# Agent attention with a PReLU feed-forward layer: four sign-spreading products placed between pieces of key scores

### What is the reference?

```python
# B, N, C = 2, 12480, 128; 49 agents; d_ff = 2048; fp32
def sm(a, b):
    s = scale * (a @ b.transpose(0, 2, 1))
    s = s - s.max(-1, keepdims=True)
    e = np.exp(s)
    return e / (e.sum(-1, keepdims=True) + 1e-09)
agent_v = sm(agents, k) @ v          # 49 agents look at all keys
x = sm(q, agents) @ agent_v          # every query looks at the agents
h = x.reshape(B * N, C) @ w_in       # 24960 x 2048
g = np.maximum(h, 0.0) + alpha * np.minimum(h, 0.0)
out = g @ w_out
```

### What does the change do?

The four products that spread the signs leave their places behind the last piece of scores and stand one each behind the scores of the fifth, sixth, seventh and eighth piece. They go to PSUM banks 4 to 7 instead of 0 to 3. ScalarE copies each behind the save of the same piece. The waits of the products for the last saves go, a wait for all four copies is put ahead of linear_weights (which writes bank 4), and the first tail scores of the second batch, which write bank 0, wait for the last save instead of the sign copies.

```diff
+        SIGN_BANK, FIRST_SIGNS = 4, 5
...
             def spread_signs(f):
-                pe.matmul(ps[:, f, :].rearrange("p (t c) -> p t c", c=128), ones_h[:, :], sign_diag[:, 4 * f:4 * f + 4, :],
+                pe.matmul(ps[:, SIGN_BANK + f, :].rearrange("p (t c) -> p t c", c=128), ones_h[:, :],
+                          sign_diag[:, 4 * f:4 * f + 4, :],
                           start=True, stop=True).then_inc(signs_out, 1)
...
             for m in range(1, FULL + 1):
                 first_scores(m)
-
-            pe.wait_ge(signs, 1)
-            pe.wait_ge(k_saved, FULL)
-            spread_signs(0)
-            spread_signs(1)
+                if FIRST_SIGNS <= m < FIRST_SIGNS + 4:
+                    pe.wait_ge(signs, 1)
+                    spread_signs(m - FIRST_SIGNS)
+
+            pe.wait_ge(signs_saved, 4)
             pe.wait_ge(in_wT, 16)
             linear_weights(range(0, 6))
             key_max_rows(0, K_BANK)
-            pe.wait_ge(k_saved, FULL + 1)
-            spread_signs(2)
-            spread_signs(3)
             key_max_everywhere(0, K_BANK)
...
-            pe.wait_ge(signs_saved, 4)
+            pe.wait_ge(k_saved, FULL + 1)
             tail_scores(1, 0)
...
             for m in range(FULL + 1):
                 act.wait_ge(k_scored, m + 1)
                 save_wide(0, m, SMALL if m == 0 else 2 * ((m - 1) % 2))
-            for f in range(4):
-                act.wait_ge(signs_out, f + 1)
-                act.activation(sign_diag[:, 4 * f:4 * f + 4, :], ps[:, f, :].rearrange("p (t c) -> p t c", c=128),
-                               ACT.Copy).then_inc(signs_saved, 1)
+                if FIRST_SIGNS <= m < FIRST_SIGNS + 4:
+                    f = m - FIRST_SIGNS
+                    act.wait_ge(signs_out, f + 1)
+                    act.activation(sign_diag[:, 4 * f:4 * f + 4, :],
+                                   ps[:, SIGN_BANK + f, :].rearrange("p (t c) -> p t c", c=128),
+                                   ACT.Copy).then_inc(signs_saved, 1)
```

### What does the profiler show before the change?

One profiled execution on the slowest core, in us unless ns is written; L12 is line 12 of the kernel. 1 busy time (PEld: TensorE's weight loads), 2 busy tenths in 40 slices (PEclk: granted clock), 3 DMA queues, 4 the chain that ended last, 5 costly groups with the idle time before them and its releaser, 6 DMA issues.

```text
span 880.0 us, 15168 instructions
## 1 busy us (share of the span) xinstructions
PE 872.7 (99%) x5392; PEld 440.6 (50%) x5392; DVE 658.1 (75%) x976; ACT 517.5 (59%) x721; POOL 70.8 (8%) x95
## 2 busy tenths in 40 slices
PE   9999999999999999999999999999999999999998
PEld 9854555555544545444444444444444444444445
DVE  4788788777878687787777777777777777777754
ACT  2556667666565556555666556565665665665553
POOL 4722111211000000000000000000000000000000
PEclk9999999999999999999999999999999999999999
DMA  9943222222222331121112112111111121111110
GB/s 353 364 156 104 63 65 88 81 63 84 85 88 88 110 127 38 39 53 46 38 39 64 37 42 61 39 40 58 40 51 46 40 63 36 42 60 35 30 36 22
DMA packets 60429, 66.26 MB, mean 75 GB/s; under 512 B 36416, under 2 KB 41952, under 8 KB 59360
## 3 DMA queue, kind: packets, MB, share of 16 engines
q1 hardware_dynamic: 59952, 65.51, 23.9%
q10 hardware_dynamic: 432, 0.16, 0.1%
HBM read 41.60 MB, written 12.78 MB: 62 GB/s over the span
## 4 chain that ended last, share of the span: by engine, by line
PE 96%; DVE 2%; DMA 1%; SPq 1%; ACT 0%; issue 0%; DVEq 0%; ACTq 0%
PE ps L726 58%; PE ps L696 20%; PE ps L717 8%; PE ps L516 2%; PE ps L661 1%; PE ps L591 1%; PE ps L583 1%; PE ps L742 1%; PE ps L871 1%; DVE r_lo L1413 1%; SPq L368 1%; PE ps L621 1%; DMA kv_s<-kT 0%; DVE k_top L1260 0%; PE ps L692 0%; PE ps L641 0%
## 5 line engine op out<-in xcount | busy, mean ns | idle before, releaser
L1413 DVE SCALAR_TENSOR_TENSOR r_lo<-ps,r_hi 128x1024 f16<-128x1024 f32 (+1 forms) x392 | 455.1, 1212 | 177.0 <-ACT r_hi L1135 177.0
L1135 ACT ACTIVATE r_hi<-ps 128x1024 f16<-128x1024 f32 (+1 forms) x392 | 373.3, 1019 | 177.8 <-PE ps L717 170.6
L726 PE MATMUL ps<-r_hi,w_hi 128*128 128x512 f16 (+1 forms) x784 | 241.3, 381 | 0.0
L726 PE MATMUL ps<-r_hi,w_lo 128*128 128x512 f16 (+1 forms) x784 | 237.8, 381 | 0.0
L726 PE MATMUL ps<-r_lo,w_hi 128*128 128x512 f16 (+1 forms) x784 | 237.1, 380 | 0.0
L696 PE MATMUL ps<-PT,M_a 128*128 128x512 f16 x768 | 214.3, 381 | 0.4 <-issue 0.4
L726 PEld LDWEIGHTS ps<-r_lo,w_hi 128*128 128x128 f16 x784 | 76.6, 98 | 84.3
L726 PEld LDWEIGHTS ps<-r_hi,w_hi 128*128 128x128 f16 x784 | 76.4, 98 | 81.6 <-issue 3.0
L696 PEld LDWEIGHTS ps<-PT,M_a 128*128 128x128 f16 x768 | 63.2, 98 | 107.9 <-issue 51.9
L726 PEld LDWEIGHTS ps<-r_hi,w_lo 128*128 128x128 f16 x784 | 71.4, 98 | 72.2
L1142 ACT ACTIVATE y<-ps,out_unscale 128x512 f32<-128x512 f32 x48 | 33.0, 687 | 95.6 <-PE ps L726 95.6
(11 more groups left out here) (169 smaller groups left out, 638.1 us busy)
## 6 DMA issues: line engine op xcount, KB each, us to landing
q_s<-qT SPq DMA_DIRECT2D x48, 256.0 KB, 2.7
out<-y SPq DMA_DIRECT2D x48, 256.0 KB, 2.0
kv_s<-kT SPq DMA_DIRECT2D x23, 512.0 KB, 4.1
kv_s<-vP SPq DMA_DIRECT2D x12, 514.5 KB, 8.1
kv_s<-vS SPq DMA_DIRECT2D x6, 1028.5 KB, 6.0
PR<-PT SPq DMA_DIRECT2D x147, 32.0 KB, 1.8
PT<-stack SPq DMA_TRANSPOSE x196, 2.3
w_lin<-w_out SPq DMA_DIRECT2D x1, 1024.0 KB, 11.3
```

Source lines behind the costliest of these rows:

```text
L726: mm = pe.matmul(ps[:, OUT, 0:wide], w[:, 2 * p + u, :], r[:, p, u, 0:wide], start=(p == 0 and u == 0 and k == 0), stop=(p == PAIRS - 1 an ...
L1135: act.activation(r_hi[:, p, :, 0:wide], ps[:, at:at + 2, 0:wide], ACT.Relu).then_inc(hi_ready, 1)
L1413: dve.scalar_tensor_tensor(out=r_lo[:, p, :, 0:wide], in0=ps[:, at:at + 2, 0:wide], scalar=0.0, in1=r_hi[:, p, :, 0:wide], op0=ALU.max, op ...
```

### What were the times without the change?

| | |
|---|---|
| median of three runs | 882.77 us (880.76 to 882.85) |
| the profiled execution | 881.79 us, span 880.0 us |
| TensorE matmul busy | 872.7 us, 99% of the span |
| VectorE busy | 658.1 us, 75% |
| ScalarE busy | 517.5 us, 59% |
| GpSimd busy | 70.8 us, 8% |
| granted TensorE clock | full in all 40 slices |
| chain that ended last | TensorE 96%, VectorE 2% |

### What was predicted before the run?

TensorE was taken to set the pace where the change acts and to be packed behind 30.12 us. The forecast added 882.77 + 0.9 = 883.6 us, then predicted 883.5 us, range 881.8 to 884.6 us.

### What happened to the run time?

New time over old: 1.002, so close to no change.

The changed kernel took 884.63 us, the median of 22 executions (882.23 to 887.41), against 882.65 us (880.76 to 885.11) of the kernel before on the same chips. The ratio is 1.002, with a 95% interval of 1.0012 to 1.0029. It is slower by 2.0 us. The forecast was 883.5 us, with a range up to 884.6 us. That the change would stay within 0.3% came true and so did its sign; the delay that was added up, 0.9 us, is half of the measured one, and the median lies 0.03 us above the range.

The account below looks back on a forecast made before the run.

Parts of the forecast that it names:

- Products among the scores delay the chain by 0.9 us: Four products moved ahead of the ninth piece's scores cost TensorE about 0.22 us each, about 0.9 us in all.
- VectorE's chain from the ninth save is what counts: Behind the last scores, the path runs from ScalarE's ninth-piece save at 21.80 us over VectorE's maxima to TensorE at 30.12 us.
- removing the products behind the last scores saves nothing: Behind the last scores, the second pair at 29.40 us ended before the 30.12 us product could start; removal shortens nothing.
- the freed room "turns into waiting": Behind the last scores, the room left by the moved products becomes TensorE waiting; nothing gives the 0.9 us back.
- The starting value: Whole kernel before the change: 882.77 us, to which the forecast added 0.9 us.
- The rival that ends on the other side: Products hide under fp32 scores' weight loads; last maxima and the 30.12 us product come up to 0.6 us earlier: 882.2 us.
- no change within 0.3% is by far the likeliest: Whole kernel: chance 0.92 of staying within 0.3%, 0.03 of faster and 0.05 of slower by over 0.3%.

### Why the change made the kernel slower, and what the forecast missed

The 1.6 to 2 us have two causes of about the same size. Four products now stand ahead of the work that a chain on other engines waits for, which is 0.76 us in the traces. And TensorE's clock falls to half more often, because the place that the products left stands empty: a mean granted clock under 1.0, called lowered here, was found in 28 of 33 executions, against 68 of 128 of the kernel before.

Both kernels have a wait of 1.15 us near 62 us that brings the clock down in some executions. With it filled by five idle products, and on one chip, the kernel before took 882.06 us in the mean (none of 11 lowered) and the changed kernel 883.73 us (5 of 12 lowered), 1.67 us more. The seven executions of the latter that were not lowered took 883.09 us. So the place is worth 883.09 - 882.06 = 1.03 us here and the early clock falls 883.73 - 883.09 = 0.64 us. With the changed kernel's two new waits at 29 to 31 us, where the sign products used to stand, filled as well it took 882.89 us and none of 12 was lowered. That would make it 0.84 us for the falls and 0.83 us for the place, but this was measured on another chip, on which the kernel before took 882.36 us at full clock and not 881.82 us. The sum, 1.67 us, fits the difference of the two kernels as they are, 884.55 - 882.98 = 1.57 us. Full-clock executions of one kernel scatter by some 0.6 us, so a mean of 12 is good to about 0.2 us and a difference of two to about 0.3 us: "half each" is not known better than that.

- **Products among the scores delay the chain by 0.9 us: right in mechanism, a little large in size.** The forecast took 0.22 us for each from one start to the next. A piece of scores with a product behind it took 0.19 us more than one without, so four cost 0.76 us: from ScalarE's save of the fifth piece to that of the ninth it was 7.14 us before and 7.90 us after. The product that spreads the key maxima started at 31.00 us instead of 30.12 us, but 0.09 us of this stood there before the first of the four: the first keys arrive at slightly other times in each execution. In time, against the kernel before at full clock on the same chip, four idle products in that place gave 0.5 us and, with the later wait filled, 0.74 us, the changed kernel with both waits filled 0.5 us, and the comparison above 1.03 us. These lie around the 0.76 us of the traces, within their error. At 62 us the profiled executions of the two kernels were only 0.64 us apart (62.24 and 62.88 us). The kernel before spent 1.15 us there from its first products with M_a to the next ones and the kernel after 0.96 us; but another trace of the kernel before has 0.95 us, so this is a difference between executions and nothing that the kernel gives back.
- **That VectorE's chain from the ninth save is what counts: right.** From that save to the product that spreads the maxima it took 8.32 us before and 8.35 us after. With the products behind the ninth to the twelfth piece and the waits for their copies relaxed, it took 8.73 us, 0.4 us more, and the save itself was not delayed. The time of that kernel is too uncertain to tell the two apart: four full-clock executions took 882.52 us, 0.7 us over the kernel before on the same chip.
- **That removing the products behind the last scores saves nothing: right.** With them left out altogether the full-clock executions took 882.20 us on one chip and 881.90 us on another, where the kernel before with them took 882.36 and 881.71 us.
- **That the freed room "turns into waiting" and nothing follows from it: this is the step that failed.** The sum priced the waiting at zero because the chain is no longer for it. But the waits of 0.58 and 0.65 us behind the last scores brought the granted clock to 0.50 in part of the executions, as traces of two kernels with them show at 33 us. With the wait near 62 us filled, kernels that had these waits (the changed one, and twice one without sign products) were lowered in 5 of 12, 2 of 12 and 5 of 12 executions, and kernels without them (the one before, the changed one with idle products in them, and the one before with four more products among the scores), each on the same chip as one of the former, in 0 of 11, 0 of 12 and 0 of 12. Such an execution runs at half speed for some us in a stretch in which TensorE is packed: in the kernel without sign products the lowered executions took 883.57 and 883.28 us, the others 882.20 and 881.90 us.
- **The starting value was taken for a constant.** The page of before, one execution, showed full clock in all 40 slices, and the sum began from the median as if all executions were so. But 68 of 128 executions of that kernel were lowered, by the wait near 62 us. Filling it gave 0.85 us (882.91 to 882.06 us, means on one chip).
- **The rival that ends on the other side** (the products hide under weight loads, and the maxima come sooner): it did not happen. The products took 0.19 of their 0.22 us, and from the end of the last scores to the product that spreads the maxima it stayed 3.2 us (30.12 - 26.96 us before, 31.00 - 27.81 us after).
- **That no change within 0.3% is by far the likeliest: right, and partly by luck.** The ratio is 1.0012 to 1.0029. The forecast rested on a sum that held half of what happened; the half that it left out was of the same size and still fitted in. The sum itself, 882.77 + 0.9 us, is 883.7 and not the 883.6 us given; nothing hangs on this.

The Trainium skill ("TensorE: Matmul & The Clock Gate", Part 1) says that the array's clock has two levels and that activity holds it at the upper one. The traces agree: the windows show 1.00 or 0.50 for whole microseconds and nothing between that lasts. The Trainium skill (same page and part) also calls the number of slow matmuls at a kernel's start run-variable. Here the falls in the middle of a kernel vary in the same way: the same changed kernel was lowered in 28 of 33 executions, in one trace at 64 us alone and in another at 33 and at 67 us.

What stays open: whether the fall near 64 us needs the 1.15 us wait alone or also the fp32 key scores of 49 columns behind it (filling the wait was enough, the scores alone were not tried). Why a fall there lasted 6.8 us in one trace of the changed kernel and in one with four more products among the scores, and half as long in a trace of the kernel before, is not shown either; that the later position lengthens falls at this place is not excluded. And the two waits do not explain everything: with the products behind the ninth to the twelfth piece, waits of 0.86 and 0.65 us stood behind the last scores and the later wait was open, yet only 3 of 12 executions were lowered.

### What carries over to other kernels?

Work that fills a wait on TensorE can have a second use beside its result: here it kept the clock up. Before moving it, look at what will stand in its place, and if nothing will, leave it or try idle products in the gap: where the engine waited anyway they cost nothing that could be measured here (3.17 us from linear_weights to the product that spreads the maxima with them, 3.19 us without). And a product moved "into a busy stretch" is paid nearly in full (0.19 of 0.22 us here) if what a chain on another engine waits for comes after it: look for the first save that the chain hangs on, and stay behind it. Last, list the clock of many executions and compare on one chip before explaining 0.2%: one profiled execution at full clock did not show that half of them were not, and the kernel before took 881.71 us at full clock on one chip and 882.36 us on another.

### What did the runs show of the hardware that was not expected?

- Two waits of 0.58 and 0.65 us within two microseconds, in a stretch otherwise full of fp32 products, were enough for a fall of the granted clock from 1.00 to 0.50, in 12 of 36 executions (three runs of two kernels with these waits and the later one filled; the fall itself is seen in one trace of these, at 32 to 35 us). With two 512-column fp16 products in each, and the later one filled, none of 12 fell.
- A single wait of 1.15 us, followed by fp32 scores of 49 columns, stands in the kernel before, of which 68 of 128 executions were lowered; the one trace of it with a fall has it at 64.6 us. Five idle products in it ended that, and the kernel with them is the fastest here: 882.08 us, ratio 0.9986 (0.9977 to 0.9994) to the kernel before.
